# Interleaving the small recurrence matmuls of two tiles on four quarters of TensorE's array

**Profiler page.** The page is one execution under the profiler, slowest core; times in us unless marked ns, Lnnn a source line. Parts: engine busy times, 40 slices in busy tenths (PEclk is TensorE's granted clock), DMA queues, the critical chain, the costliest instruction groups (busy, mean ns, idle before and its releaser), DMA issues.

```text
span 754.0 us, 22430 instructions
## 1 busy us (share of the span) xinstructions
PE 741.3 (98%) x9652; PEld 668.3 (89%) x9652; DVE 454.9 (60%) x759; ACT 340.2 (45%) x704; POOL 59.6 (8%) x97
## 2 busy tenths in 40 slices
PE   8999999999999989999999999999999999999997
PEld 6667999999999989999999988888899999999987
DVE  1976966874893885588122644443466666666663
ACT  5377346237336324623424444433444444444443
POOL 2333100100100010010000000000000000000000
PEclk9999999999999999999999999999999999999999
DMA  9970360350243025031113576610000000000001
GB/s 306 338 235 13 122 180 31 91 172 31 75 138 95 30 83 180 30 107 44 44 44 124 164 230 184 183 59 1 11 22 22 21 21 21 21 21 21 22 22 31
DMA packets 39703, 67.74 MB, mean 90 GB/s; under 512 B 4096, under 2 KB 27776, under 8 KB 39616
## 3 DMA queue, kind: packets, MB, share of 16 engines
q1 hardware_dynamic: 36656, 61.62, 26.6%
q10 hardware_dynamic: 2960, 4.82, 1.7%
HBM read 47.55 MB, written 18.87 MB: 88 GB/s over the span
## 4 chain that ended last, share of the span: by engine, by line
PE 95%; ACT 2%; DVE 1%; DMA 1%; issue 1%; ACTq 0%
PE ps L1490 29%; PE ps L538 13%; PE ps L502 13%; PE ps L515 13%; PE ps L1503 5%; PE ps L1449 3%; PE ps L1364 3%; PE ps L1372 3%; PE ps L1406 3%; PE ps L527 3%; PE ps L1460 3%; PE ps L1423 2%; PE ps L1435 1%; PE ps L1474 1%; DMA kt<-in_keys 1%; ACT gd L1209 1%
## 5 line engine op out<-in xcount | busy, mean ns | idle before, releaser
L1277 ACT COPY asb<-ps 128x256 f32<-128x256 f32 x96 | 35.7, 372 | 157.0 <-PE ps L1490 156.6
L1085 DVE TENSOR_TENSOR msb<-asb,ps 128x256 f32<-128x256 f32 x88 | 36.6, 416 | 96.5 <-ACT asb L1277 96.2
L538 PE MATMUL ps<-woh,uth 128*128 128x384 f32 x192 | 64.7, 337 | 0.5 <-DVE utl L455 0.5
L538 PE MATMUL ps<-woh,utl 128*128 128x384 f32 x192 | 64.5, 336 | 0.0
L538 PE MATMUL ps<-wol,uth 128*128 128x384 f32 x192 | 64.3, 335 | 0.0
L455 DVE TENSOR_TENSOR utl<-ps,uth 128x512 fp32r<-128x512 f32 x48 | 31.1, 686 | 47.9 <-ACT uth L343 47.9
L329 ACT ACTIVATE e<-ps,stats 128x1024 f32<-128x1024 f32 x24 | 26.8, 1116 | 67.6 <-DVE stats L421 67.6
L1490 PE MATMUL ps<-xh,w1h 128*128 128x256 f32 x288 | 56.8, 306 | 0.0
L502 PE MATMUL ps<-mh,w34h 128*128 128x512 f32 x144 | 56.0, 389 | 0.0
L502 PE MATMUL ps<-ml,w34h 128*128 128x512 f32 x144 | 56.0, 389 | 0.0
L502 PE MATMUL ps<-mh,w34l 128*128 128x512 f32 x144 | 56.0, 389 | 0.0
(11 more groups left out here) (164 smaller groups left out, 1634.5 us busy)
## 6 DMA issues: line engine op xcount, KB each, us to landing
m_dram<-msb SPq DMA_DIRECT2D x42, 256.0 KB, 2.5
mrest<-m_dram SPq DMA_DIRECT2D x36, 256.0 KB, 5.9
kt<-in_keys SPq DMA_DIRECT2D x12, 512.0 KB, 5.9
vs<-in_vtok SPq DMA_DIRECT2D x6, 768.0 KB, 7.8
ks<-in_ktok SPq DMA_DIRECT2D x6, 768.0 KB, 4.9
out<-wst SPq DMA_DIRECT2D x48, 96.0 KB, 2.1
z<-in_queries SPq DMA_DIRECT2D x12, 256.0 KB, 7.3
mfirst<-m_dram SPq DMA_DIRECT2D x12, 256.0 KB, 5.4
```

The source lines that it names most:

```text
L538: ins = pe.matmul(ob[s], xx[:, j, k, :], w[:, 4 * j + k, :], start=(j == 0 and k == 0 and p == 0), stop=(j == 1 and k == 3 and p == 2))
L1085: dve.tensor_tensor(stage(half, f)[:, f % 2, :], asb[:, f % 2, :], bbank[f % 2], ALU.mult).then_inc(product, 1)
L1277: act.copy(asb[:, f % 2, :], abank[f % 2]).then_inc(a_kept, 1)
```

**Timings so far.**

| | before |
|---|---|
| median of 3 runs | 757.89 us (753.14 to 759.24) |
| span of the profiled execution | 754.0 us |
| TensorE matmul busy | 741.3 us (98%), 9652 instructions |
| VectorE busy | 454.9 us (60%) |
| ScalarE busy | 340.2 us (45%) |
| share of the chain of waits on TensorE | 95% |

**Computes.**

```python
k_n = k / (norm(k) + 1e-06)
for t in range(S):                                   # S = 768
    y[:, :, t] = einsum('bhd,bhde->bhe', q[:, :, t], state)
    v_old = einsum('bhde,bhd->bhe', state, k_n[:, :, t])
    state = state + beta_t * einsum('bhd,bhe->bhde', k_n[:, :, t], v[:, :, t] - v_old)
h = ((x @ w1) * (x @ w2)) @ w3                       # x: 3072 x 384, F = 1024
x2 = h @ w_out
h = x2 @ w_in;  e = exp(h - max(h));  solu = h * e / (sum(e) + 1e-9)
out = layer_norm(solu) * g_ln @ w_out2
```

**Modification.** The second tile of a pair has its results placed on the other half of the partitions: the one on which its keys lie. Its matmuls of grams, of keys times state and of the update then use the two quarters of the array that the first tile does not use, and the matmuls of the two tiles alternate in one loop. Semaphores, evictions and masks follow: grams are made, waited for and evicted for two tiles at a time, and the evictions of a pair's diagonals take both tiles in one instruction. The grams of the next group's first two tiles move behind the first half of the solution, the query grams behind fill 4, and both state updates behind both outputs. Outputs bring the tile's rows back to where the state update reads them. Values and betas are laid out for it on the host.

```diff
+        def c_rows(bb, g):
+            at = 64 * (bb ^ g)
+            return slice(at, at + C)
...
+        def c_half_rows(bb, g, half):
+            at = 64 * (bb ^ g) + HB * (half ^ g)
+            return slice(at, at + HB)
+        def sum_rows(bb, g):
+            at = 64 * (1 - (bb ^ g))
+            return slice(at, at + D)
...
+            def keep_diagonals(n, tt, banks):
+                act.wait_ge(gram, TPG * n + NP * (tt + 1))
...
+                for half in range(2):
                     for place in range(2):
+                        at = 64 * half + HB * place
+                        kept = gd[at:at + HB, NP * tt * H:NP * (tt + 1) * H, :].rearrange(
+                            "p (g h) c -> p g h c", g=NP)
+                        ins = act.copy(kept, banks[at:at + HB, :, :, HB * place:HB * (place + 1)])
+                ins.then_inc(gd_kept, NP)
...
-            def key_gram(par, tile, bank):
+            def key_grams(par, tt, banks):
                 for h in range(H):
-                    for bb in range(2):
-                        r = state_rows(bb)
-                        ins = pe.matmul(bank[u_rows(bb), h, :], kt[r, par, tile, h, :], kt[r, par, tile, h, :],
-                                        start=True, stop=True)
-                ins.then_inc(gram, 1)
+                    for g in range(NP):
+                        for bb in range(2):
+                            r, tile = state_rows(bb), NP * tt + g
+                            ins = pe.matmul(banks[c_rows(bb, g), g, h, :], kt[r, par, tile, h, :],
+                                            kt[r, par, tile, h, :], start=True, stop=True)
+                ins.then_inc(gram, NP)
...
-            def k_state(n, par, tt, g):
+            def k_states(n, par, tt):
+                pe.wait_ge(state, TPG * n + NP * tt)
                 for h in range(H):
-                    for bb in range(2):
-                        r = state_rows(bb)
-                        ins = pe.matmul(chain[g][u_rows(bb), hc(h)], kt[r, par, tile, h, :], us[r, g, bb, hc(h)],
+                    for g in range(NP):
+                        for bb in range(2):
+                            r = state_rows(bb)
+                            ins = pe.matmul(chain[g][c_rows(bb, g), hc(h)], kt[r, par, NP * tt + g, h, :],
...
-                            r = half_rows(bb, g, half)
-                            ins = pe.matmul(chain[g][r, hc(h)], ti[r, par, (NP * tt + g) * H + h, :],
+                            r, to = c_half_rows(bb, g, half), half_rows(bb, g, half)
+                            ins = pe.matmul(chain[g][to, hc(h)], ti[r, par, (NP * tt + g) * H + h, :],
                                             right[g][r, hc(h)], start=True, stop=True,
-                                            tile_position=(r.start, r.start))
+                                            tile_position=(r.start, to.start))
...
+            def add_states(n, par, tt):
                 for h in range(H):
+                    for g in range(NP):
+                        for bb in range(2):
+                            r, tile = u_rows(bb), NP * tt + g
+                            ins = pe.matmul(sbank[g][sum_rows(bb, g), hc(h)],
...
                 for tt in range(2):
-                        k_state(n, par, tt, 0)
-                        k_state(n, par, tt, 1)
+                        k_states(n, par, tt)
                     fill(tt, 0)
-                    if early and n > 0:
-                        for tile in range(NP):
-                            next_key_gram(n, tile)
-                    if ahead and tt == 1:
-                        next_query_gram(n, NP)
...
                     apply_inverse(n, par, tt, 0, rhs, u1_done)
...
                     else:
+                        if early:
+                            next_key_grams(n, 0)
+                        elif ahead:
+                            next_query_grams(n, 1)
                         fill(tt, 1)
-                    if early:
-                        next_key_gram(n, 2)
-                    if ahead and tt == 1:
-                        next_query_gram(n, NP + 1)
                     cross_half(n, par, tt)
                     fill(tt, 2)
                     if early:
-                        next_key_gram(n, 3)
+                        next_key_grams(n, 1)
                     fill(tt, 3)
-                    if early:
-                        for tile in range(NP):
-                            next_query_gram(n, tile)
                     apply_inverse(n, par, tt, 1, rhs2, u2_done)
                     fill(tt, 4)
+                    if early:
+                        next_query_grams(n, 0)
                     outputs(n, par, tt, 0)
-                    add_state(n, par, tt, 0)
                     outputs(n, par, tt, 1)
-                    add_state(n, par, tt, 1)
+                    add_states(n, par, tt)
                     fill(tt, 5)
```

More of the change, by code:

```diff
@@ L692, in attention_programs @@
         both = ps[:, 0:NP, 0:DM]
-        gbank = [ps[:, 2 + j, :].rearrange("p (h c) -> p h c", c=C) for j in range(NP)]
-        first_a = [ps[:, b, :].rearrange("p (h c) -> p h c", c=C) for b in (0, 1, 6, 7)]
-        first_p = [ps[:, b, :].rearrange("p (h c) -> p h c", c=C) for b in (2, 3, 6, 7)]
+        gbanks, first_a1 = [ps[:, b:b + NP, :].rearrange("p g (h c) -> p g h c", c=C) for b in (2, 6)]
+        first_a = [ps[:, 0:NP, :].rearrange("p g (h c) -> p g h c", c=C), first_a1]
+        first_p = [gbanks, first_a1]
         abank = [ps[:, 4 + j, 0:HT] for j in range(2)]
@@ L928, in keep_pt @@
                 dve.wait_ge(p_gram, TPG * n + tile + 1)
+                g = tile % NP
                 for bb in range(2):
-                    r = u_rows(bb)
-                    ins = dve.tensor_tensor(z[r, par, bb, tile, :, :], bank[r],
-                                            mask[r, tile % NP, :].unsqueeze(1).to_broadcast([C, H, C]), ALU.mult)
+                    c = c_rows(bb, g)
+                    ins = dve.tensor_tensor(z[u_rows(bb), par, bb, tile, :, :], bank[c],
+                                            mask[c, g, :].unsqueeze(1).to_broadcast([C, H, C]), ALU.mult)
                 ins.then_inc(pt_made, 1)
@@ L1104, in group @@
                     system_rows(n + 1)
-                    for g in range(NP):
-                        keep_pt(n + 1, nxt, g, gbank[g])
                 product_of(0, 4)
                 if ahead:
+                    for g in range(NP):
+                        keep_pt(n + 1, nxt, g, gbanks[:, g])
                     coefficients(n + 1, nxt)
@@ L1129, in group @@
                 if ahead:
-                    keep_pt(n + 1, nxt, NP, gbank[0])
+                    keep_pt(n + 1, nxt, NP, gbanks[:, 0])
                 if n == 0:
@@ L1145, in group @@
                 if ahead:
-                    keep_pt(n + 1, nxt, NP + 1, gbank[1])
+                    keep_pt(n + 1, nxt, NP + 1, gbanks[:, 1])
                 if ahead:
@@ L1178, in vector @@
             for tile in range(TPG):
-                keep_pt(0, 0, tile, first_p[tile])
+                keep_pt(0, 0, tile, first_p[tile // NP][:, tile % NP])
             for n in range(NG):
@@ L1200, in scale_first_v, with keep_corners @@
                 ins.then_inc(v_first, 1)
-            def keep_diagonal(n, tile, bank):
-                act.wait_ge(gram, TPG * n + tile + 1)
-                if tile == 0 and n >= 1:
+            def keep_diagonals(n, tt, banks):
+                act.wait_ge(gram, TPG * n + NP * (tt + 1))
+                if tt == 0 and n >= 1:
                     act.wait_ge(inverse, n)
-                for bb in range(2):
+                for half in range(2):
                     for place in range(2):
[L1208 to L1214, removed]
-                for bb in range(2):
[L1216 to L1222, removed]
+                        at = 64 * half + HB * place
[3 more added lines that the diff above has]
+                ins.then_inc(gd_kept, NP)
+            def keep_corners(n, tt, banks):
+                for g in range(NP):
+                    for bb in range(2):
+                        ins = act.copy(a21[half_rows(bb, g, 0), n % 2, NP * tt + g, :, :],
+                                       banks[c_half_rows(bb, g, 0), g, :, HB * (1 - g):HB * (2 - g)])
+                ins.then_inc(gram_kept, NP)
             def keep_u(q, half, done, kept):
@@ L1246, in keep_state @@
                 for bb in range(2):
-                    rows = state_rows(bb)
-                    ins = act.copy(us[rows, g, bb, :], sbank[g][rows, :])
+                    ins = act.copy(us[state_rows(bb), g, bb, :], sbank[g][sum_rows(bb, g), :])
                 ins.then_inc(state, 1)
@@ L1300, in group @@
                     a_of(0)
-                    if early and n > 0:
-                        keep_gram(n + 1, 0)
                     keep_u(q, 0, u1_done, u1_kept)
-                    if early and n == 0:
```

(118 more changed lines are left out.)

**After the run.** The kernel now needs 1.2% less time.

The kernel after the change takes 745.39 us (median of 13 runs, 742.03 to 750.07), beside 754.54 us before (13 runs, 751.23 to 759.24). The ratio is 0.9882, 95% interval 0.9859 to 0.9905: 1.2% faster, about 9 us. The forecast was 728 us. The profiled execution has a span of 740.3 us, beside 754.0.

A forecast was written before the change was run, and what follows sets the result against it. TensorE was taken to bound the kernel from group 1 on. Of about 40 us of shorter matmuls 34 were counted, less 4 us of waits: a net 30 us off 757.9, giving 728 us, range 715 to 747.

The forecast's parts named there:

- Four quarters halve the steps: In grams, keys times state and updates, four array quarters working at once instead of two would halve the matmul times.
- The doubt that tiles sharing array columns would queue: Loads in array columns shared between tiles may partly queue, so 34 of about 40 us gain was taken.
- A full group loses 7.7 us: Halved grams, keys times state and updates take 7.7 us off each full group, 31 us over four.
- VectorE will lag by 0.7 us a group: At the next group's right-hand side VectorE lags, costing 0.7 us a group, 4 us with the first group.
- The opening and the second pair of the first group win 5 us: Before the full groups, the first group's second pair loses 2.9 us and the opening 2.
- The last group loses 3.7 us: In the last group, halved matmul times take off 3.7 us.
- The way to the other side: Shared-column loads or results serialize, records stay 31 ns, waits add about 1 us a group: about 764 us; over 1% slower: 0.07.

**Why the prediction was wrong.**

The prediction said 728 us (715 to 747) from 757.9, a drop of 30; against 754.54 measured beside it the kernel fell by 9. Its direction held, and the steps did get as short as it said; about a third of the gain arrived.

*Four quarters halve the steps.* Right. A pair's keys times state went from 2.0 to 1.08 us, key and query grams from 2.0 to between 1.08 and 1.14, the update of a pair from 1.7 to 0.86. The doubt that tiles sharing array columns would queue cost a reserve of 6 us in the sum and was nearly empty. The Trainium skill, "TensorEngine Tiling (Array Packing)", section "Key Properties", says that different tiles can load weights and multiply in parallel, and the trace agrees. With only the alternation undone (first tile's matmuls before the second's) the kernel took 750.2 us and keys times state 1.88 us.

*A full group loses 7.7 us.* The matmuls did lose 7.3 us a group (15.7 to 8.4 us for these steps), but the groups lost 4.3, 0.9, 3.6 and 1.5 us. This is the step that failed: the prediction took matmul time for group time, and priced waits at 0.7 us a group. In group 3 TensorE stood idle for 3.8 us, 2.4 of them in one stop, and lost 1.4 us more to a fill at a lower clock.

*The main cause of what was measured* is late instruction blocks. TensorE runs 256 instructions from a block and receives the next by DMA. At the start of a group 2.5 MB of loads keep the DMA engines 98% busy, and a block that mostly starts within about 1 us elsewhere starts 2 to 4 us late there. Before the change TensorE took 5.1, 5.6 and 4.3 us for the block in hand at the starts of groups 2, 3 and 4, and the next had landed after 1.8, 3.3 and 0.9. After it TensorE took 4.0, 4.0 and 2.1 us, the block landed after 5.4, 5.3 and 3.1, and TensorE stopped for 2.60, 2.37 and 2.14 us. Both sides moved: blocks got shorter, and they end nearer to the issue of the loads. Faster matmuls are the smaller part of the shorter blocks: with the new order of steps kept but one tile's matmuls before the other's they last 4.3, 4.5 and 2.7 us. Then a second cost: the granted clock averaged 0.68 and 0.74 of full in the 3.4 and 2.4 us after the stop in group 3, and a fill of 18 matmuls took 3.8 us instead of 2.35. Stop and slow fill are 4.1, 3.8 and 3.6 us of groups 2, 3 and 4. The run that shows it as cause moved two loads of together 1.5 MB away from the start of a group and changed nothing else: 732.83 us, groups of 57.3, 57.4 and 59.0 us instead of 61.9, 61.5 and 61.3. The same move in the old kernel gave 753.72 us, no difference. And with 64 more TensorE instructions ahead of the program two of the stops moved by 32 matmul records.

*VectorE will lag by 0.7 us a group.* The right engine, at the wrong place. The prediction expected the lag at the next group's right-hand side, from the inverse. With 3.6 us a group cut out of the inverse the kernel took 743.15 us, within the noise of the kernel after. With the loads moved as well it took 728.94 us instead of 732.83, but in the two traces groups 2 and 3 are as long with the lighter inverse as without, so where those 3.9 us come from stays open. TensorE waits for products of VectorE in the fills instead, 0.8 to 1.6 us a group, 5.7 us in all and none before. Even with the loads moved a group lasts 57.3 us where 62.8 less 7.3 would be 55.5, and 1.3 to 1.6 of the 1.8 us between are these waits.

*The opening and the second pair of the first group win 5 us*, of which waits in that group take a part. Group 1 began at 101.5 us instead of 101.2: nothing won. Here too TensorE stands for 2.56 us at a block boundary (after instruction 960), where the block started 7.7 us late behind the first loads and the block in hand lasted 7.3 us; before the change it lasted 8.3 us, the packet landed after 8.4, and the stop was 1.2 us. And at the very start the first pair's key grams, now done in half the time, are followed by 2.0 us of waiting for the second pair's keys, which are still being loaded. What keeps the opening from gaining was not tried.

*The last group loses 3.7 us.* Right: 3.7 measured. It has no bulk loads and no stop.

*The way to the other side*, tiles in shared columns one after another with the moved grams and updates adding waits, to about 764 us, did not come about.

**What to carry to other kernels.**

When many small matmuls are made to run faster, look at how long TensorE takes for 256 instructions there (the order of steps sets it as much as their speed does) and at what the DMA engines do in the same microseconds. "Issue" idle in the middle of a uniform burst, at distances that are multiples of 256 instructions, is a late instruction block; move bulk loads to stretches with more wide matmuls, where a block lasts longer (5.8 and 8.9 us where the moved loads began here). A change that takes busy time off the bounding engine is to be priced per stage, as the next thing that limits it there: here the other engines' products took 1.3 to 1.6 us of 7.3 a group, and the instruction supply up to 4.1.

**What the runs showed of the hardware.**

- Four 64 x 64 tiles of the array, two and two sharing rows and columns, take 17 to 18 ns a float32 matmul record between them in grams and keys times state, beside 31 ns for two, and 13 beside 27 ns in the update; 64 records of the former took 1.08 to 1.14 us, after the change and with the later loads alike.
- TensorE's instructions came in 16 KB packets of 256, and TensorE ran dry as if never more than the block in hand and the one after it were in store; a packet took 0.9 to 2.2 us for itself and started up to 5 us late beside 200 to 350 GB/s of loads (up to 9 us in the opening). TensorE went on 1.3 to 1.6 us after it had landed.
- A stop can be dearer than its length: in the kernel after, fills of 18 matmuls behind the stops of 2.60, 2.37 and 2.14 us took 3.78 to 3.85 us instead of 2.35, at a granted clock of 0.68 over the 3.4 us behind the stop in group 3. It need not be: behind stops of 2.05 and 1.94 us with the lighter inverse, and of 2.07 us before the change, the granted clock stayed at 1.00, while it averaged 0.67 behind one of 1.73 us with one tile's matmuls first. The waits of up to 1.0 us for a product show no fall of the clock.
